# Head of a fused attention and MoE kernel: the order of four splits, unit 12's scores, and who adds the softmax's constant

**Profile.** The page is one execution under the profiler, slowest core; times in us unless marked ns, Lnnn a source line. Parts: engine busy times, 40 slices in busy tenths (PEclk is TensorE's granted clock), DMA queues, the critical chain, the costliest instruction groups (busy, mean ns, idle before and its releaser), DMA issues.

```text
span 1051.0 us, 18037 instructions
## 1 busy us (share of the span) xinstructions
PE 1031.8 (98%) x5803; PEld 895.1 (85%) x5804; DVE 648.7 (62%) x1935; ACT 477.6 (45%) x986; POOL 118.2 (11%) x122
## 2 busy tenths in 40 slices
PE   8899999999999999999999999999999999999997
PEld 4788888888898889889888888988879889889896
DVE  6887777767876777755757755545545436545422
ACT  7776565556665556545554233323323323233211
POOL 0000000200200020020012011111121111211211
PEclk9999999999999999999999999999999999999999
DMA  7567734744643342132365535442523415423312
GB/s 213 165 195 223 237 112 150 241 141 141 199 146 118 98 160 84 41 121 81 113 219 181 161 90 170 140 131 77 181 88 121 167 63 189 133 70 132 114 50 101
DMA packets 77064, 146.02 MB, mean 139 GB/s; under 512 B 11964, under 2 KB 14780, under 8 KB 76864
## 3 DMA queue, kind: packets, MB, share of 16 engines
q1 hardware_dynamic: 68032, 124.90, 37.9%
q0 software_dynamic: 8960, 20.21, 5.4%
HBM read 124.08 MB, written 46.78 MB: 163 GB/s over the span
## 4 chain that ended last, share of the span: by engine, by line
PE 92%; DVE 2%; ACT 2%; issue 2%; SPq 1%; DMA 1%; DVEq 0%; POOL 0%; POOLq 0%; ACTq 0%
PE bank L1344 24%; PE bank L1346 24%; PE bank L1345 23%; PE bank L1508 8%; PE bank L1325 3%; PE bank L1312 2%; PE bank L1291 1%; PE bank L1516 1%; PE bank L1292 1%; PE bank L1439 1%; PE bank L1446 1%; ACT x_sc L642 1%; PE bank L1363 1%; SPq L403 0%; DMA qk_raw<-in_qk 0%
## 5 line engine op out<-in xcount | busy, mean ns | idle before, releaser
L1344 PE MATMUL bank<-w_hi,g_hi 128*128 128x512 f32 x312 | 127.5, 409 | 1.1 <-DVE g_lo L1221 0.9
L1346 PE MATMUL bank<-w_hi,g_lo 128*128 128x512 f32 x312 | 122.6, 393 | 0.0
L1345 PE MATMUL bank<-w_lo,g_hi 128*128 128x512 f32 x312 | 122.0, 391 | 0.0
L697 ACT ACTIVATE relu<-bank 128x384 f32<-128x384 f32 x96 | 47.3, 492 | 151.0 <-PE bank L1346 150.9
L930 DVE SCALAR_TENSOR_TENSOR relu<-relu,sb_scale 128x384 f32<-128x384 f32 x96 | 59.2, 617 | 66.2 <-ACT relu L697 66.1
L563 POOL DMA_INDIRECT rows_scratch<-x,slot x36 | 39.3, 1091 | 503.6 <-DVE x L1011 494.4
L797 ACT ACTIVATE g_hi<-bank 128x384 fp32r<-128x384 f32 x56 | 27.5, 492 | 141.5 <-PE bank L1346 141.5
L1188 DVE SCALAR_TENSOR_TENSOR g_lo<-bank,g_hi 128x384 fp32r<-128x384 f32 x56 | 31.1, 556 | 72.6 <-ACT g_hi L797 72.4
L642 ACT ACTIVATE x_sc<-x_sc,least 128x256 f32<-128x256 f32 (+1 forms) x144 | 69.8, 488 | 7.6 <-DVE least L877 7.1
L807 ACT ACTIVATE relu<-bank 128x512 f32<-128x512 f32 x34 | 20.4, 599 | 115.8 <-PE bank L1508 115.8
L924 DVE TENSOR_TENSOR w_now_lo<-stage_a,w_now_hi 128x1024 fp32r<-128x1024 f32 x48 | 58.7, 1224 | 19.5 <-ACT w_now_hi L691 19.2
(11 more groups left out here) (217 smaller groups left out, 2739.5 us busy)
## 6 DMA issues: line engine op xcount, KB each, us to landing
stage_a<-in_w_first SPq DMA_DIRECT2D x92, 256.0 KB, 3.0
stage_a<-in_w_second SPq DMA_DIRECT2D x92, 256.0 KB, 3.4
qk_raw<-in_qk SPq DMA_DIRECT2D x120, 128.0 KB, 2.7
y_scratch<-in_blank SPq DMA_DIRECT2D x13, 768.0 KB, 6.0
stage_b<-in_w_first SPq DMA_DIRECT2D x28, 256.0 KB, 3.0
stage_b<-in_w_second SPq DMA_DIRECT2D x28, 256.0 KB, 3.8
rows_scratch<-in_blank SPq DMA_DIRECT2D x8, 774.0 KB, 6.4
rows<-rows_scratch SPq DMA_DIRECT2D x8, 774.0 KB, 6.9
```

Source lines behind the costliest of these rows:

```text
L697: act.activation(relu[:, (t * C1 + c) % GR, :], h_bank[c % 2][:, 0:TOK1], ACT.Relu).then_inc(relu_ready, 1)
L1344: pe.matmul(psum, lh, rh, start=(first and n == 0), stop=False)
L1345: pe.matmul(psum, lh, rl, start=False, stop=False)
L1346: done = pe.matmul(psum, ll, rh, start=False, stop=(last and n == len(pairs) - 1))
```

**Timings so far.**

| what | number |
|---|---|
| time, median of 3 runs (lowest to highest) | 1051.67 us (1049.68 to 1051.96) |
| time of the profiled execution | 1053.08 us |
| span of the profile | 1051.0 us |
| granted TensorE clock, mean of the span | 0.996 |
| PE busy, share of the span | 98% |
| PE busy, and granted clock, from 20 to 24 us | 2.39 us, 0.83 |
| the same from 24 to 28 us | 4.00 us, 0.75 |
| the same from 28 to 32 us | 2.54 us, 1.00 |
| the same from 32 to 36 us | 3.27 us, 0.61 |
| the same from 36 to 40 us | 3.26 us, 0.97 |
| VectorE busy from 44 to 48 us | 3.89 us |
| one exponential, L642, mean (two per unit) | 488 ns |
| one subtraction of the bias, L877, mean (two per unit) | 405 ns |

**Reference program.**

```python
# attention: q, k, v of (4, 8, 576, 64)
scores = scale * q @ k.T + bias          # window of 128 keys, else -1e9
attn = np.exp(scores - scores.max(-1))
attn = attn / (attn.sum(-1) + 1e-09)
x = attn @ v                             # laid out as (2304, 512)
# MLP: 512 -> 2048 -> 512
h = x @ w_in
r = np.maximum(h, 0.0)
x = (s * (r * r) + b) @ w_out
# experts: top 2 of 8 gates, 512 -> 1024 -> 512 each, weighted sum
```

**Change tried.** On ScalarE and VectorE the splits of units 12 to 15 move from beats 8 to 12 to beat 10 and behind the head's beats, and VectorE rounds the first weights ahead of unit 12's bias. On TensorE unit 12's scores come behind the turns of units 10 and 11, with four idle products behind them, and a beat has three idle products from beat 4 on (none where the values are weighed). GpSimd adds the constant to the sums of units 0 to 11, for three units ahead of the seam's cast and for the others behind it. SyncE issues the third round of weights ahead of beat 10 instead of beat 12; the fourth stays at beat 12.

```diff
--- before.py
+++ after.py
@@ -46,7 +46,7 @@
 WEIGH = 6
 LEAD = 4 * (BLK1 - 1) + WEIGH - 1
 FREE = 12
-WARM, BETWEEN = 6, 1
+WARM = 6
 XS = 4
 VS = 3
 SROUNDS = C1 + (T1 - 1) * (C1 // 2) + C2
@@ -432,9 +432,10 @@
                         load_v(n + 1)
 
                 for i in range(LEAD):
+                    if i == LEAD - 3:
+                        load_round(sp, EARLY)
                     if i == LEAD - 1:
-                        for r in range(EARLY, 2 * EARLY):
-                            load_round(sp, r)
+                        load_round(sp, EARLY + 1)
                     beat(i)
                     if i == 4:
                         load_round(sp, 0)
@@ -565,10 +566,22 @@
                                 in_=x2[:, j, :], in_offset=None).then_inc(scattered, 16)
 
                 pool.memset(ones[:], 1.0).then_inc(ones_set, 1)
+                def add_eps(i):
+
+                    pool.wait_ge(exp_done, i + 1)
+                    if i >= HP:
+                        pool.wait_ge(inverted, i - HP + 1)
+                    pool.tensor_scalar(total_eps[:, i % HP, :], total[:, i % HP, :], EPS, None, ALU.add
+                                       ).then_inc(eps_added, 1)
+
+                for i in range(3):
+                    add_eps(i)
                 pool.wait_ge(seam_in, 16)
                 pool.tensor_copy(seam[:], seam_f).then_inc(seam_cast, 1)
                 pool.memset(one[:], 1.0).then_inc(const_done, 1)
                 pool.memset(seen[:], 0.0).then_inc(const_done, 1)
+                for i in range(3, LEAD - 1):
+                    add_eps(i)
                 pool.wait_ge(const_in, CONSTS * 16)
                 pool.tensor_copy(before[:], before_f[:]).then_inc(const_done, 1)
                 pool.wait_ge(rows_blank, E * 16)
@@ -667,12 +680,14 @@
                     exps(i)
                     if i > WEIGH and (i - 1 - WEIGH) % HP == 0:
                         x_of_block((i - 1 - WEIGH) // HP)
+                    if i == LEAD - 3:
+                        split(3, 0)
                     if i >= TURN:
                         copy_t(i - TURN)
                     if i + 2 < HP:
                         slopes(i + 2)
-                    if HP <= i < LEAD - 2:
-                        split(i // HP + 1, i % HP)
+                    if HP <= i < 2 * HP:
+                        split(2, i - HP)
 
                 def beat(i):
                     if i < UNITS:
@@ -754,11 +769,13 @@
                 copy_t(LEAD - 3)
                 copy_t(LEAD - 2)
                 round_weights(0, 0, None)
+                split(3, 1)
                 exps(LEAD - 1)
+                split(3, 2)
                 x_of_block(BLK1 - 1)
                 round_weights(1, 1, None)
-                for i in (LEAD - 2, LEAD - 1):
-                    split(i // HP + 1, i % HP)
+                split(3, 3)
+                split(4, 0)
                 act.wait_ge(const_in, CONSTS * 16)
                 act.wait_ge(const_done, 3)
                 for t in range(T1):
@@ -882,8 +899,10 @@
 
                 def normalise(i):
                     keys, hp = keys_of(i // HP)[0], i % HP
-                    dve.wait_ge(exp_done, i + 1)
-                    dve.tensor_scalar(total_eps[:, hp, :], total[:, hp, :], EPS, None, ALU.add).then_inc(eps_added, 1)
+                    if i >= LEAD - 1:
+                        dve.wait_ge(exp_done, i + 1)
+                        dve.tensor_scalar(total_eps[:, hp, :], total[:, hp, :], EPS, None, ALU.add
+                                          ).then_inc(eps_added, 1)
                     dve.wait_ge(eps_added, i + 1)
                     dve.reciprocal(inv[:, hp, :], total_eps[:, hp, :]).then_inc(inverted, 1)
                     dve.wait_ge(inverted, i + 1)
@@ -913,11 +932,12 @@
                     if i >= 1:
                         normalise(i - 1)
                     if i == LEAD - 2:
+                        rest_of_qk(3, 0)
                         normalise(i)
                     if i > WEIGH and (i - 1 - WEIGH) % HP == 0:
                         rest_of_x((i - 1 - WEIGH) // HP)
-                    if i > HP:
-                        rest_of_qk((i - 1) // HP + 1, (i - 1) % HP)
+                    if HP < i <= 2 * HP:
+                        rest_of_qk(2, i - 1 - HP)
 
                 def rest_of_weights(r, p):
                     dve.wait_ge(w_hi_done, r + 1)
@@ -1042,11 +1062,13 @@
 
                 for i in range(LEAD - 1):
                     head_beat(i)
+                rest_of_weights(0, 0)
+                rest_of_qk(3, 1)
                 add_bias(LEAD - 1)
-                rest_of_weights(0, 0)
+                rest_of_qk(3, 2)
                 rest_of_x(BLK1 - 1)
                 rest_of_weights(1, 1)
-                rest_of_qk((LEAD - 2) // HP + 1, (LEAD - 2) % HP)
+                rest_of_qk(3, 3)
                 dve.wait_ge(const_in, CONSTS * 16)
                 dve.wait_ge(const_done, 3)
                 for t in range(T1):
@@ -1456,17 +1478,20 @@
                 pe.wait_ge(ones_set, 1)
                 idle_products(bank[2], WARM)
                 scores(0)
-                for i in range(LEAD):
-                    if i + 1 < LEAD:
+                for i in range(LEAD - 1):
+                    if i + 1 < LEAD - 1:
                         scores(i + 1)
                     after_mlp(i)
-                    if 1 <= i < LEAD - 1:
+                    if i >= WEIGH and (i - WEIGH) % HP == 0:
+                        weigh_values((i - WEIGH) // HP)
+                    elif i >= 1:
                         if i >= 4:
                             pe.wait_ge(t_copied, i - 3)
-                        idle_products(t_of(i - 1), BETWEEN)
-                    if i >= WEIGH and (i - WEIGH) % HP == 0:
-                        weigh_values((i - WEIGH) // HP)
+                        idle_products(t_of(i - 1), 3 if i >= HP else 1)
+                transposes(LEAD - 3)
                 transposes(LEAD - 2)
+                scores(LEAD - 1)
+                idle_products(bank[2], 4)
                 weigh_values(BLK1 - 1)
                 for t in range(T1):
                     if t == 1:
```

**Estimate beforehand.** No single engine bounds the head: PE waits for VectorE, VectorE and ScalarE for each other and for transfers. The terms, 0 + 1.7 + 0.5 = 2.2 us slower, gave 1053.9 us, between 1050.6 and 1056.4.

**After the run.** About level: a run takes 0.49% more time than it did.

| | before | after |
|---|---|---|
| time, median of 5 runs each | 1051.23 us | 1056.80 us |
| lowest to highest | 1049.68 to 1051.96 | 1054.54 to 1058.69 |
| profiled execution: time, span, mean granted clock | 1053.08, 1051.0, 0.996 | 1058.69, 1056.9, 0.993 |
| MLP's first product starts | 37.87 us | 41.69 us |
| first and sixth ReLU of the MLP start | 40.34, 67.22 us | 45.60, 73.26 us |

The ratio is 1.0049, 95% interval 1.0038 to 1.0060: slower by 5.1 us. The profiled execution of before was slower than its timed ones, and that of after the slowest of its five, so the lines are read for what happens, and the sizes of the effects are taken from the ratios.

What follows compares the result with a forecast made beforehand.

Steps and rivals of the forecast that it cites:

- the two early terms: Head up to unit 11's turns: a 1.8 us delay by unit 8 and a later gain of about 1.8 us, cancelling.
- GpSimd's additions stand behind the seam's cast: Head, unit 3: its addition comes late on GpSimd, VectorE's work no longer hides in a wait; 1.8 us cost by unit 8.
- Three splits leave beats 8 to 10: Beats 8 to 10: VectorE sheds rests and additions; with fuller clock about 1.8 us returns by unit 11's turns.
- The third weighing at full clock: End of the head: idle products win back 1.6 us of the last weighing's 3.63, a gain hidden by a longer chain.
- Block 2's x behind unit 12's exponentials: End of the head: x is rounded only after unit 12's bias, exponentials and a split; chain about 1.7 us longer.
- The clock of the first products: Start of the MLP: TensorE idles over 4 us, which may lower its clock for the first products; 0.5 us more.
- Beyond it the work is the same, so I let the shift run to the end.: After the MLP's first product: unchanged work, so the shift of that product's start, 2.2 us in sum, lasts to the end.

**Why the direction was right and the size was not.**

The forecast was 1053.9 us, slower by 2.2, between 1050.6 and 1056.4; measured were 1056.80 us and a ratio of 1.0049 (1.0038 to 1.0060), slower by 5.1 us. The time lies 0.4 us beyond the range, though the ratio's interval reaches back into it. In the terms of the forecast, the two early terms were to cancel, the chain behind them to cost 1.7 us and the clock 0.5; in the profiles they left 1.99, 1.83 and 1.44 us, and 0.78 us came on top. The main cause of the loss is the order of work at two places, and together they make 4.2 of the 5.1 us (by the two intervals, give or take 1.6): with units 3 and 4 added on GpSimd ahead of the seam's cast, and block 2's x taken ahead of unit 12's exponentials, the changed kernel ran at 1.0009 of the kernel before (0.9999 to 1.0019). The first edit alone brought it from 1.0049 to 1.0030, the second alone to 1.0024; with intervals of 0.001 to each side, which of the two weighs more is open.

**GpSimd's additions stand behind the seam's cast.** The prediction said that unit 3's addition would come late, that VectorE's work would no longer hide in a transfer's wait, and that this would cost 1.8 us by unit 8. The mechanism was right: VectorE waited 3.48 us for GpSimd. The Trainium skill, "PSUM — Partial Sum Buffer", section "Engine vs sequencer instructions", says that the queues of ScalarE, VectorE and GpSimd are strictly first in, first out; the trace agrees: GpSimd made unit 3's addition only behind the seam's cast, at 13.85 us, and VectorE's inverse followed at 14.10. The size is the step that failed. Unit 5's exponentials started 0.93 us late (15.51 us against 14.58), where 1.3 were forecast, and unit 8's bias 3.77 us late in the profile. Only 1.1 us of that is order, with some 0.4 us of play by when transfers land: so much was lost there with the same queue and a full clock, in the kernel with x moved ahead and in the kernel before with GpSimd's part alone (21.73 and 21.71 us against 20.59). The rest came with TensorE's clock, which was granted at 0.50, its 1.2 GHz level, from 16 to 20 us after TensorE had waited 3.13 us. From unit 3's turn to unit 8's bias it took 9.52 us, and 6.75 to 6.77 us in those two kernels, whose clock held; with 14 idle products put ahead of that turn the clock held too, and it took 6.72 us. The prediction had a lowered clock only at the end of the head. The Trainium skill, "TensorE: Matmul & The Clock Gate", section "What's actually happening", says that the array's clock is full or half, set by how busy TensorE has lately been; the trace agrees with that much, by the 0.50 behind the wait. It did not fall in every execution: behind a wait of 2.35 us at the same place it stayed full. With GpSimd's part alone on the kernel before the time was 1052.80 us, 1.0013 of before (1.0004 to 1.0023), so this queue costs by itself as well. How often the clock fell in the timed executions isn't shown, so what it added here is shown for the profiled execution alone; the changed kernel's five lie 4.15 us apart, 1054.54 us at a mean clock of 0.997 and 1058.69 at 0.993.

**Three splits leave beats 8 to 10.** Forecast was a gain of 1.8 us between unit 8 and unit 11's turns, from the splits, the additions and a fuller clock together. Measured: the lag fell from 3.77 us at unit 8's bias to 1.99 at unit 11's inverse, 1.8 us. The size was right, and about half of it is the clock, which the forecast did not price: this stretch took 9.97 us before, at a granted clock of 0.83 and 0.75, and 9.12 us with TensorE's part alone, whose splits and additions stayed where they were and whose clock was full. In the changed kernel it took 8.19 us. That the other 0.93 us are the splits and the additions is an inference. The two early terms did not cancel, since the first had grown to 3.77.

**The third weighing at full clock.** Forecast was a gain of 1.6 us, hidden; it took 1.97 us in place of 3.63. With TensorE's part alone on the kernel before, the weighing was as short and the time 0.9995 of before (0.9986 to 1.0005). So the gain was real in the profile and small in the time: the timed executions of before ran from 1049.3 to 1053.0 us, and its profiled one, with the slow weighing, took 1053.08. The prediction took the slow weighing of one trace for the rule. With GpSimd's part alone, which kept TensorE's old order, it was slow again (3.28 us), so how often it comes is open.

**Block 2's x behind unit 12's exponentials.** Forecast was a chain 1.7 us longer than the old one, from unit 11's normalisation to the first product. Measured, from unit 11's inverse: 9.14 us against 7.31, 1.83 longer. Right in mechanism and size. ScalarE waited 2.35 us for unit 12's bias, which stood on VectorE behind the weights' rest and a split's rest. For the last 1.2 of them (37.33 to 38.53 us) the finished weighing lay in its bank. Moving x ahead was worth 2.6 us of time. In its profile the same stretch took 6.60 us, TensorE's wait of 2.40 us ahead of the first product was gone, and the clock from 40 to 44 us was 1.00.

**The clock of the first products.** Forecast were over 4 us of idle TensorE and 0.5 us more. TensorE waited 1.22 and 2.40 us, with unit 13's scores between. From the first product's start to its ReLU it took 3.91 us against 2.47, 1.44 more, with the clock at 0.68 from 40 to 44 us. This term was too small by a factor of nearly three. Behind it another 0.78 us was lost by the sixth ReLU, so that the shift of 3.82 us at the first product became 6.04.

**"Beyond it the work is the same, so I let the shift run to the end."** This step failed as well, in its choice of the mark. With both orders mended the first product started at 35.29 us, 2.58 us earlier than before, and only 0.80 us of that was left at the sixth ReLU: TensorE waited 2.48 us for unit 13's bias. In this passage the pace is VectorE's row of rests and biases, and its mark, unit 13's bias (39.30 against 40.10 us), foretold the 0.80 exactly. In three more kernels whose clock was full from 40 to 48 us, TensorE's part alone, GpSimd's part alone and the changed kernel with x moved ahead, that bias shifted by -1.55, -0.25 and +0.44 us and the sixth ReLU by -1.42, -0.25 and +0.45, while the first product had shifted by -1.54, -0.26 and -1.34. Where the clock is low as well, neither mark is enough. With both orders mended and the mean clock at 1.0, an execution took 1051.38 us; three of before at 1.0 took 1049.31 to 1049.91. What keeps the two apart was not tested. Unit 12's bias behind the weights' rest on VectorE is the part of the change's order that stayed; SyncE's earlier third round of weights was never run alone; and with TensorE's part alone two executions at 1.0 took 1050.13 and 1051.52 us, so some of the gap may lie there.

**What to carry to other kernels.**

Before a small operation is given to another engine, read what its queue waits for at that time: one wait for a transfer there stops the engine that was to be relieved, and the operation belongs ahead of that wait. When the end of a stage is reordered, follow the result that the next stage needs through every engine's queue, and let nothing of a later unit stand ahead of it. Price a new wait of TensorE with the lower clock that may follow, do not book a slow stretch of one trace as a gain to be had while the timed executions spread by as much, and take the shift at the engine that sets the pace of the next stage.

**What the runs showed of the hardware.**

- The same place in the code ran at either clock. Behind unit 3's turn, after TensorE had waited 3.13 us in one execution and 2.35 us in another, the granted clock was 0.50 and 1.00, and the weighing of 16 small products took 1.98 and 1.09 us.
- The clock was low behind shorter waits as well: in before's profile TensorE waited 1.46 us and 0.73 us around unit 11's turn, each for one engine, and the weighing behind them took 3.63 us at a granted clock of 0.61 (32 to 36 us). With GpSimd's part alone the waits were 1.25 and 0.73 us and the weighing took 3.28 us at 0.67. In all six kernels that had unit 12's scores and four idle products ahead of the weighing, it took 1.97 us.
- The granted clock of the profile is best read together with the length of a product. From 8 to 12 us it reads 1.00 before and after the change, yet unit 5's four score products took 1.23 us in the one profile (at 10.42 us) and 0.70 in the other (at 8.98 us).
- The addition on 128x2 numbers took 0.21 us on GpSimd and 0.16 to 0.17 on VectorE. Handed over, VectorE's inverse began 0.25 us after GpSimd's addition had begun (9.00 and 9.25 us, 12.04 and 12.29 us).
